# Soft-capped attention and a SoLU MLP in one kernel: scores of pairs 2 to 7 from halves split once, as 64-row tiles

## The diff under test

Pairs 2 to 5 get split halves instead of plain operands; pairs 6 and 7 are loaded once instead of twice. In both, the high and low halves of a pair's q and k lie with one head on rows 0 to 63 and the other on rows 64 to 127, and three float32r matmuls of 64 rows make a head's scores, the two heads in turn. The halves of pairs 2 to 5 lie in the part of the w_out halves that is filled later. Pairs 6 and 7 are split at slots 9, 10 and 17, 18; from pair 8 on all is as before. Some loads of w_in and w_out and the rounding of w_out move by one or two slots.

```diff
-PLAIN = PAIRS_PER_BATCH
+EARLY = 2
+LATE = 8
...
-WOUT_SLOT = [21, 25, 28, 29, 31, 33, 35, 36]
+WOUT_SLOT = [20, 24, 27, 29, 31, 33, 35, 36]
...
-def split_slot(n):
-
-    return {PLAIN: 9, PLAIN + 1: 17}.get(n, NQ * (n - 1))
+def split_slots(n):
+
+    if n < PAIRS_PER_BATCH + 2:
+        return {PAIRS_PER_BATCH: (9, 10), PAIRS_PER_BATCH + 1: (17, 18)}.get(n, (NQ * (n - 1) - 1, NQ * (n - 1)))
+    return NQ * (n - 1), NQ * (n - 1) + (1 if n < LATE else 2)
...
+        def halves(n):
+
+            j = n % 2
+            if n < PAIRS_PER_BATCH:
+                w, at = (wout_hi, wout_lo)[j], FC // 2 * DM
+                return tuple(w[:, at + i * S:at + (i + 1) * S] for i in range(4))
+            return q_mix[j][:, 0, :], q_mix[j][:, 1, :], k_hi[j][:, 0, :], k_lo[j][:, 0, :]
...
             def load_first(n):
-                if n >= 3:
+                if n >= EARLY + 3:
+                    sp.wait_ge(early_split, 2 * (n - 3 - EARLY + 1))
+                elif n >= 3:
                     sp.wait_ge(scores_done, NQ * (n - 2))
...
-                if slot in WIN_SLOT[:-1]:
-                    load_win(WIN_SLOT.index(slot) + 1)
+                if slot - 1 in WIN_SLOT[:-1]:
+                    load_win(WIN_SLOT.index(slot - 1) + 1)
+                if slot - 2 in WOUT_SLOT[:-2]:
+                    load_wout(WOUT_SLOT.index(slot - 2) + 2)
...
+            def split_first(n):
+                (q, k), (q_hi, _, k_hi_, k_lo_) = raw(n), halves(n)
...
+                settle()
+                pool.tensor_scalar(k_hi_, k, 1.0, 1.0, ALU.mult, ALU.mult).then_inc(rounded, 1)
+                pool.tensor_scalar(q_hi, q, 1.0, 1.0, ALU.mult, ALU.mult).then_inc(rounded, 1)
+                pool.wait_ge(rounded, at + 1)
+                pool.tensor_tensor(k_lo_, k, f32(k_hi_), ALU.subtract).then_inc(split, 1)
+
+            def split_second(n):
...
+                pool.wait_ge(rounded, at + 2)
+                pool.tensor_tensor(q_lo, q, f32(q_hi), ALU.subtract).then_inc(split, 1)
...
+                if i == FC // 2:
+                    pool.wait_ge(scores_done, NQ * PAIRS_PER_BATCH)
...
                 if t == 0:
-                    act.wait_ge(wout_split, FC)
+                    act.wait_ge(wout_split, FC - 1)
...
+                elif n < PAIRS_PER_BATCH and g == 0:
+                    pe.wait_ge(early_split, 2 * (n - EARLY + 1))
...
-                for e in range(2):
-                    dst = score_bank(group)[0:QT, e, 0:S]
-                    if n < PLAIN:
-                        q, k = (a[e * D:(e + 1) * D, :] for a in plain(n))
-                        last = pe.matmul(dst, k[:, keys], q, start=True, stop=True)
+                if n < LATE:
+                    if n < EARLY:
+                        q, k = raw(n)
+                        terms = ((k, q),)
                     else:
-                        q = q_mix[j][:, e, :]
+                        q_hi, q_lo, k_hi_, k_lo_ = halves(n)
+                        terms = ((k_hi_, q_lo), (k_lo_, q_hi), (k_hi_, q_hi))
+                    for i, (k, q) in enumerate(terms):
+                        for e in range(2):
+                            rows = slice(e * D, (e + 1) * D)
+                            last = pe.matmul(score_bank(group)[0:QT, e, 0:S], k[rows, keys], q[rows, :], start=(i == 0),
+                                             stop=(i == len(terms) - 1))
+                else:
+                    for e in range(2):
+                        dst, q = score_bank(group)[0:QT, e, 0:S], q_mix[j][:, e, :]
                         pe.matmul(dst, k_lo[j][:, e, keys], q, start=True, stop=False)
                         last = pe.matmul(dst, k_hi[j][:, e, keys], q, start=False, stop=True)
```

More of the change, by code:

```diff
@@ L75 @@
 WIN_SLOT = [3, 7, 11, 15, 19, 23]
-WOUT_SLOT = [21, 25, 28, 29, 31, 33, 35, 36]
-FIRST_BATCH = NQ * PLAIN + NQ
-def split_slot(n):
-    return {PLAIN: 9, PLAIN + 1: 17}.get(n, NQ * (n - 1))
+WOUT_SLOT = [20, 24, 27, 29, 31, 33, 35, 36]
+FIRST_BATCH = NQ * PAIRS_PER_BATCH + NQ
+def split_slots(n):
+    if n < PAIRS_PER_BATCH + 2:
+        return {PAIRS_PER_BATCH: (9, 10), PAIRS_PER_BATCH + 1: (17, 18)}.get(n, (NQ * (n - 1) - 1, NQ * (n - 1)))
+    return NQ * (n - 1), NQ * (n - 1) + (1 if n < LATE else 2)
 def round_of(slot):
@@ L164, in build @@
         waits_settled = sem("waits_settled")
+        early_rounded = sem("early_rounded")
+        early_split = sem("early_split")
         qk_rounded = sem("qk_rounded")
@@ L212, in x_halves, with raw @@
             return tuple(a[:, t % 2, :, :] for a in (x_hi, x_lo))
-        def plain(n):
-            return tuple(x_ring[:, 2 * (n % 3) + i, S:RING] for i in range(2))
+        def raw(n):
+            if n < PAIRS_PER_BATCH:
+                return tuple(x_ring[:, 2 * (n % 3) + i, S:RING] for i in range(2))
+            return tuple(a[n % 2][:, :] for a in (q_raw, k_raw))
+        def halves(n):
+            j = n % 2
+            if n < PAIRS_PER_BATCH:
+                w, at = (wout_hi, wout_lo)[j], FC // 2 * DM
+                return tuple(w[:, at + i * S:at + (i + 1) * S] for i in range(4))
+            return q_mix[j][:, 0, :], q_mix[j][:, 1, :], k_hi[j][:, 0, :], k_lo[j][:, 0, :]
         def lnt_of(t, g):
@@ L246, in splits_until @@
         def splits_until(n, e):
-            return 4 * (n - PLAIN) + 2 * (e + 1)
+            if n < LATE:
+                return 2 * (n - PAIRS_PER_BATCH + 1)
+            return 2 * (LATE - PAIRS_PER_BATCH) + 4 * (n - LATE) + 2 * (e + 1)
         def splits_before(slot):
-            return sum(2 * (slot > split_slot(n)) + 2 * (slot > split_slot(n) + 2) for n in range(PLAIN, PAIRS))
+            return sum((1 if n < LATE else 2) * (slot > at) for n in range(PAIRS_PER_BATCH, PAIRS)
+                       for at in split_slots(n))
         def inv_steps(n):
-            return 3 * (n + 1) + max(0, n + 1 - PLAIN)
+            return 3 * (n + 1) + max(0, n + 1 - PAIRS_PER_BATCH)
         block = ctx.enter_context(nc.Block())
@@ L261, in _, with load_first, load_once, load_twice @@
         def _(sp):
-            def load_plain(n):
-                if n >= 3:
+            def load_first(n):
+                if n >= EARLY + 3:
+                    sp.wait_ge(early_split, 2 * (n - 3 - EARLY + 1))
+                elif n >= 3:
                     sp.wait_ge(scores_done, NQ * (n - 2))
-                for dst, src in zip(plain(n), (qT, kT)):
+                for dst, src in zip(raw(n), (qT, kT)):
                     sp.dma_start(dst, src[2 * n:2 * n + 2].rearrange("h d s -> (h d) s")).then_inc(plain_in[n % 3], 16)
-            def load_qk(n, e):
-                if n > PLAIN:
-                    sp.wait_ge(qk_split, splits_until(n - 1, e))
+            def load_once(n):
+                if n >= PAIRS_PER_BATCH + 2:
+                    sp.wait_ge(qk_split, splits_until(n - 2, 1))
+                for dst, src in zip(raw(n), (qT, kT)):
+                    sp.dma_start(dst, src[2 * n:2 * n + 2].rearrange("h d s -> (h d) s")).then_inc(qk_in[n % 2], 16)
+            def load_twice(n, e):
+                sp.wait_ge(qk_split, splits_until(LATE - 2 + e if n == LATE else n - 1, e))
                 for half in range(2):
@@ L297, in _ @@
             first_k = kT[0:2].rearrange("h d s -> (h d) s")
-            sp.dma_start(plain(0)[1][:, 0:QT], first_k[:, 0:QT]).then_inc(k_first, 16)
-            sp.dma_start(plain(0)[0], qT[0:2].rearrange("h d s -> (h d) s")).then_inc(q_first, 16)
-            sp.dma_start(plain(0)[1][:, QT:S], first_k[:, QT:S]).then_inc(k_rest, 16)
+            sp.dma_start(raw(0)[1][:, 0:QT], first_k[:, 0:QT]).then_inc(k_first, 16)
+            sp.dma_start(raw(0)[0], qT[0:2].rearrange("h d s -> (h d) s")).then_inc(q_first, 16)
+            sp.dma_start(raw(0)[1][:, QT:S], first_k[:, QT:S]).then_inc(k_rest, 16)
             load_v(0)
-            load_plain(1)
+            load_first(1)
             sp.dma_start(gain_sb[:, :], gain).then_inc(gain_in, 16)
@@ L305, in _ @@
             load_v(1)
-            load_plain(2)
-            load_qk(PLAIN, 0)
-            load_qk(PLAIN, 1)
+            load_first(2)
             for slot in range(GROUPS):
@@ L314, in _ @@
                     store(OUT_1_SLOT.index(slot - 2), 1)
-                if g == 3 and n + 3 < PLAIN:
-                    load_plain(n + 3)
+                if slot - 1 in WIN_SLOT[:-1]:
+                    load_win(WIN_SLOT.index(slot - 1) + 1)
+                if slot - 2 in WOUT_SLOT[:-2]:
+                    load_wout(WOUT_SLOT.index(slot - 2) + 2)
+                if g == 3 and n + 3 < PAIRS_PER_BATCH:
+                    load_first(n + 3)
                 if g == 2 and n > 0 and n + 1 < PAIRS:
                     load_v(n + 1)
[L319 to L323, removed]
-                if slot in WIN_SLOT[:-1]:
-                    load_win(WIN_SLOT.index(slot) + 1)
+                for m in range(PAIRS_PER_BATCH, LATE):
```

(79 more changed lines are left out.)

## What the kernel has to compute

```python
# q, k, v: (4, 12, 448, 64) float32; x: (1792, 768); w_in: (768, 1024); w_out: (1024, 768)
scores = cap * tanh((q @ k.T) / sqrt(64) / cap)
attn = exp(scores - max(scores)); attn = attn / (sum(attn) + 1e-09)
x = (attn @ v)                       # heads side by side: batch*seq x 768
h = x @ w_in
e = exp(h - max(h)); solu = h * e / (sum(e) + 1e-9)
ln = (solu - mean(solu)) / sqrt(var(solu) + 1e-06) * g_ln
out = ln @ w_out
```

## Baseline

| what | value |
|---|---|
| time, median of 3 runs | 438.25 us (438.18 to 438.49) |
| time of the profiled execution | 438.09 us |
| its span | 436.3 us |
| PE busy | 425.2 us (97%) |
| PE weight loads busy | 317.6 us (73%) |
| DVE busy | 289.5 us (66%) |
| ACT busy | 254.5 us (58%) |
| GpSimd (POOL) busy | 185.0 us (42%) |

### One profiled run, no edit

The page is one execution under the profiler, slowest core; times in us unless marked ns, Lnnn a source line. Parts: engine busy times, 40 slices in busy tenths (PEclk is TensorE's granted clock), DMA queues, the critical chain, the costliest instruction groups (busy, mean ns, idle before and its releaser), DMA issues.

```text
span 436.3 us, 6051 instructions
## 1 busy us (share of the span) xinstructions
PE 425.2 (97%) x2148; PEld 317.6 (73%) x2148; DVE 289.5 (66%) x479; ACT 254.5 (58%) x291; POOL 185.0 (42%) x210
## 2 busy tenths in 40 slices
PE   8999999878999999999999999999999999999997
PEld 4333366565768768769697786976977878889997
DVE  6788899999866758548586575765675750664430
ACT  5999897847677658366474646756566521122221
POOL 3087746878763563562535608356080003220000
PEclk9999999999999999999999999999999999999999
DMA  7756432364432330322312313123210001001011
GB/s 226 193 163 206 138 127 59 96 178 146 135 92 74 113 113 13 101 84 75 99 34 81 104 57 95 55 81 104 63 42 18 18 20 38 0 0 38 18 38 54
DMA packets 25902, 36.97 MB, mean 85 GB/s; under 512 B 4368, under 2 KB 24080, under 8 KB 25872
## 3 DMA queue, kind: packets, MB, share of 16 engines
q1 hardware_dynamic: 25728, 36.59, 28.0%
q10 hardware_dynamic: 144, 0.00, 0.0%
HBM read 31.07 MB, written 5.51 MB: 84 GB/s over the span
## 4 chain that ended last, share of the span: by engine, by line
PE 85%; DVE 11%; issue 2%; ACT 1%; DMA 1%; SPq 0%; DVEq 0%; ACTq 0%
PE pv_ps L742 14%; PE out_ps L818 8%; PE h_ps L782 7%; PE out_ps L820 7%; PE out_ps L819 7%; PE h_ps L784 7%; PE h_ps L783 7%; PE s_ps L730 5%; PE s_ps L731 5%; PE s_ps L727 4%; DVE tile_sum L554 4%; PE s_ps L794 3%; DVE wout_lo L607 2%; PE pv_ps L820 1%; PE pv_ps L819 1%
## 5 line engine op out<-in xcount | busy, mean ns | idle before, releaser
L451 ACT ACTIVATE p<-s_ps,cap_sb 112x896 f32<-112x896 f32 x96 | 96.3, 1003 | 74.5 <-PE s_ps L731 66.6
L554 DVE TRANSPOSE_TENSOR_REDUCE tile_sum<-p 128x28 f32<-128x896 f32 x96 | 105.7, 1104 | 31.8 <-ACT p L457 31.5
L457 ACT ACTIVATE p<-p,cap_sb 112x896 f32<-112x896 f32 x96 | 109.1, 1137 | 3.0
L742 PE MATMUL pv_ps<-p,v 112*64 112x448 f32 x384 | 77.5, 545 | 0.0
L818 PE MATMUL out_ps<-wout_hi,lnt_lo 128*128 128x384 f32 x168 | 58.7, 350 | 0.9 <-DVE wout_lo L607 0.9
L820 PE MATMUL out_ps<-wout_hi,lnt_hi 128*128 128x384 f32 x168 | 57.3, 341 | 0.0
L819 PE MATMUL out_ps<-wout_lo,lnt_hi 128*128 128x384 f32 x168 | 57.3, 341 | 0.0
L742 PEld LDWEIGHTS pv_ps<-p,v 112*64 112x64 f32 x384 | 25.4, 136 | 42.8 <-issue 42.5
L730 PE MATMUL s_ps<-q_mix,k_lo 128*112 128x448 f32 x144 | 53.6, 372 | 2.6 <-POOL q_mix L363 2.4
L782 PE MATMUL h_ps<-win_hi,x_lo 128*128 128x512 f32 x132 | 54.8, 415 | 0.5 <-POOL x_lo L396 0.5
L731 PE MATMUL s_ps<-q_mix,k_hi 128*112 128x448 f32 x144 | 52.6, 365 | 0.0
(11 more groups left out here) (116 smaller groups left out, 671.6 us busy)
## 6 DMA issues: line engine op xcount, KB each, us to landing
q_raw<-qT SPq DMA_DIRECT2D x72, 112.0 KB, 2.6
k_raw<-kT SPq DMA_DIRECT2D x72, 112.0 KB, 2.7
v<-vP SPq DMA_DIRECT2D x48, 112.0 KB, 2.3
out<-out_rows SPq DMA_DIRECT2D x28, 192.0 KB, 1.9
solu<-w_in SPq DMA_DIRECT2D x6, 512.0 KB, 3.6
out_rows<-w_out SPq DMA_DIRECT2D x4, 384.0 KB, 3.2
wout_odd<-w_out SPq DMA_DIRECT2D x4, 384.0 KB, 3.6
x_ring<-qT SPq DMA_DIRECT2D x6, 224.0 KB, 3.3
```

What stands on the lines that cost most here:

```text
L451: act.activation(p[group % PROBS][0:QT, :, :], score_bank(group)[0:QT, :, 0:S], ACT.Tanh, scale=cap_sb[0:QT, 3:4]).then_inc(tanh_done, 1)
L457: act.activation(rows, rows, ACT.Exp, bias=cap_sb[0:QT, 4:5], scale=cap_sb[0:QT, 1:2]).then_inc(exp_done, 1)
L554: dve.tensor_reduce(tile_sum[:, g, :], p[group % PROBS][:, :, :].rearrange("p e (b j) -> p (e b) j", j=32), AX.X, ALU.add, apply_transpose ...
L742: last = pe.matmul(pv_ps[e * D:(e + 1) * D, 0:S], v[n % 2][:, e, g, :], probs[0:QT, e, :], start=(g == 0), stop=(g == NQ - 1))
```

## On the chip

New time over old: 0.9975, so close to no change.

The changed kernel takes 437.38 us, median of 12 runs (435.29 to 438.88), against 438.26 us of the kernel before (437.80 to 438.72, 12 runs). The medians differ by 0.88 us; the ratio of the two sets of runs is 0.9975, 95% interval 0.9964 to 0.9986, which is about 1.1 us and clear of noise. The forecast was 436.0 us. The profiled execution took 438.10 us (span 436.3 us, mean granted clock 0.992), so it is one of the slower ones of a kernel whose times now spread over 3.6 us, where before they spread over 0.9 us.

What follows compares the result with a forecast made beforehand. PE was taken to bound the kernel where the change acts, DVE from 56 us on. 438.25 us less 2.5 for pairs 2 to 5, plus 0.2 for GpSimd jostling with DVE, gave about 436.0 us, range 434.3 to 438.5.

Steps and rivals of the forecast that it cites:

- The early gain stays whole: From 56 us on, DVE's unchanged work and the PE-bound rest start earlier, so the 2.5 us reaches the end.
- 2.5 us: Pairs 2 to 5, PE-bound: each pair saves PE 0.8 to 1.0 us; three periods give 2.5 us.
- simply starts earlier: From 56 us on, DVE sets the pace; its work there is unchanged and moves forward with the early gain.
- should deliver in time: GpSimd, idle 10.7 us early and about 2 us a pair, fits the extra splits; 0.2 us off for jostling with DVE.
- The score group at 0.7 to 0.75 us: A new group of six fp32r matmuls for two heads takes 0.7 to 0.75 us on PE, against 0.94 us plain.
- The feared serial form (1.2 us): Two heads' matmuls do not overlap: 1.2 us a group, 442.4 us in all; slower by over 0.2% had chance 0.14.
- 0.82 us, from six weight loads at 0.14 us each: Score group's time if short matmuls each with own weights go at 0.14 us; 0.6 us if only overlapping steps count.
- 8.4 us: Period of pairs 2 to 5 after the change, from 9.26 us, just above ACT's 8.2 us.
- Pairs 6 and 7 giving nothing: Groups shrink from 0.8 to about 0.7 us, but from 56 us DVE, busy 4.86 of 5 us, sets the pace: no gain.

Runs made afterwards that it cites:

- the slots alone: Kernel before, with only the w_in and w_out loads, w_out's slots (20, 24, 27) and the eased wait of the first output copy changed: 438.32 us, ratio 1.0008.
- the kernel with one fill: Changed kernel with ten 128x128 transposes into an unused bank ahead of the last x chunk's matmuls at slot 28: 437.00 us, ratio 0.9968.

## Looking back

### Why the prediction was wrong

The change was forecast to save 2.3 us, to 436.0 us, all of it from the new scores of pairs 2 to 5. It saved 0.9 us by the medians, to 437.38 us, 1.1 us by the ratio of the runs, and hardly any of it from there.

**Main cause of the measured outcome.** While TensorE's granted clock stays up, the changed kernel is 2.2 to 2.4 us faster than the kernel before: with PE's two idle stretches filled by transposes that compute nothing it takes 435.93 us, against 438.38 us of the kernel before beside it, and 438.16 us of that kernel in its executions at full clock. Without the fills it loses 1.4 us of this in the median (437.38 us; ratios to the kernel before of 0.9975 without and 0.9943 with fills). PE idles 1.73 us to 67.7 us and 1.76 us to 97.9 us, and the granted clock then falls from the 2.4 to the 1.2 GHz level (0.53 in the 3 us from 68 us on, 0.65 in those from 98 us on). The product with v behind the second fall starts 1.66 us earlier than in the kernel before (98.89 against 100.55 us), but takes 4.92 us in place of 3.23 us, and PE's next work starts at 103.74 us against 103.71 us. Ten of the twelve executions have a mean clock below 1.000. The kernel before has a fall too, behind 2.38 us of idle time to 95.3 us, but what runs slowly there is followed by a wait for ACT, and its executions at a mean clock of 0.996 are only 0.3 us slower than those at 1.000. The prediction had no term for the clock. That missing term, 1.4 us, is as large as the distance from the forecast to the measured median. The Trainium skill, page "TensorE: Matmul & The Clock Gate", section "What's actually happening", says that the engine is throttled by default and that activity releases it, and that the number of slow matmuls at the start of one and the same kernel varies from run to run; this case shows the like in the middle of a kernel, with mean clocks of 1.000, 0.996 and 0.992 for twelve executions of one program.

**"The early gain stays whole": the step that failed.** The prediction took 2.5 us from PE's work in pairs 2 to 5, held that DVE's work from 56 us on "simply starts earlier", and carried the 2.5 us to the end. PE's three periods became only 0.85 us shorter (27.78 to 26.93 us), and it is 1.16 us ahead at slot 25 (58.09 against 59.25 us). DVE does not follow: it scales pair 5's x at 65.62 us, against 65.39 us before. From 20 to 66 us it waits 3.0 us less for ACT and PE, but 2.7 us more for w_in's rounded halves, for which GpSimd was late, and two of w_out's low halves (0.98 us each) had moved ahead of its scalings of x. With pairs 2 to 5 plain again and all else of the change kept, the kernel takes 436.85 us, no more than with them (ratios 0.9972 and 0.9975). With both idle stretches filled they are worth 0.3 us (435.93 against 436.23 us), which is not clear of noise, and in the few executions at full clock without fills 0.8 us; both are far from 2.5 us. So a lead of PE that DVE does not share was worth little here. That it also lengthens the idle time of PE behind which the clock falls is suggested and not shown: with pairs 2 to 5 plain PE idled 1.08 us in place of 1.73 us in the first stretch, and five of ten executions kept the full clock in place of two of twelve.

**GpSimd "should deliver in time".** This missed as well. PE waits 0.80 us for pair 4's split, which stands behind pair 6's in GpSimd's order, and DVE waits 2.7 us for w_in's halves. In a kernel that leaves out the low halves of pairs 2 to 5 PE's wait is gone, DVE's falls to 1.9 us, pair 5's x comes 1.26 us earlier, and the time is 435.86 us; part of this came by way of the clock, and what GpSimd's lateness costs at full clock is open. Idle time of GpSimd in the trace before was idle time behind DVE (10.7 us before its first tile of x, 1.7 to 2.7 us in each pair from then to 48 us), at fixed places of its order, and new work put elsewhere in the order does not use it: in the changed kernel it still waits 4.21 us for DVE, to 58.01 us.

**The score group at 0.7 to 0.75 us.** It takes 0.80 us. The two heads' matmuls start together, as three pairs, at 55.62, 55.91 and 56.12 us in one group, and the next matmul starts at 56.41 us: steps of 0.29, 0.21 and 0.29 us. The feared serial form (1.2 us) did not come. The prediction had also worked out 0.82 us, from six weight loads at 0.14 us each, and then discounted it; that this comes close is chance, as the steps are not six of 0.14 us but three, one near the 0.20 us of the float32r matmuls before and two that are 0.09 us longer. The Trainium skill, page "TensorE: Matmul & The Clock Gate", section "The mechanism" of its part on row and column tiling, says that matmuls in different row groups overlap; the trace agrees. With 0.80 us a pair's period is 8.68 us and not 8.4 us, which takes 0.8 us off the 2.5 us expected of three periods; the 0.80 us wait for GpSimd takes off most of the rest.

**Pairs 6 and 7 giving nothing, and the slots of w_out left out of the sum.** The prediction looked only at PE's share in pairs 6 and 7 and said nothing of w_out's slots. These two together carry the gain. In the kernel before, DVE made one low half of w_out between tile 0's statistics and its scaling, 1.13 us, and PE idled 1.51 us for that scaling. Moving w_out's slots by one removes the low half from there; with the old slots put back, the changed kernel takes 438.22 us (ratio 1.0005), and the low half and PE's wait (1.35 us) are back. But the slots alone take 438.32 us in the median, with executions from 436.58 to 441.72 us. In their trace DVE waits 1.39 us for w_out's rounding behind pair 7's long split. With pair 7 split once and in two parts, GpSimd rounds w_out 3.75 us earlier, and this wait is gone. Together, with pairs 2 to 5 plain, they give a ratio of 0.9972. Not separated is how much of the failure of the slots alone is GpSimd's and how much the clock's: none of its twelve executions kept the full clock.

The direction was right, and the size with the clock kept up, 2.2 to 2.4 us, is near the 2.3 us forecast. That is chance: the terms of the sum were others.

### What to carry to other kernels

Where one engine sets the pace from a point on, ask of a gain before that point whether this engine gets it: look at its own waits, and at the helper that feeds it, not at how far PE is ahead. A small operation that stands in a serial chain of the pacing engine (statistics, then scaling) can be worth more than 15% off the scores of four pairs (0.94 to 0.80 us a group), and whether moving it pays can depend on a second engine having been relieved. When a faster schedule leaves PE idle stretches of under 2 us on the critical path, look at the granted clock behind them and at the spread of the executions, and ask what runs while it is low; a few matmuls that compute nothing took 1.4 us off here.

### What the runs showed of the hardware that was not expected

Idle stretches of 1.73 and 1.76 us were enough for the granted clock to fall to its lower level behind them in the profiled execution, and by the mean clocks in most others. The length alone does not decide: behind 1.51 us in the kernel before (to 80.72 us), behind 1.81 us in the kernel with one fill and behind 1.85 us in that with pairs 2 to 5 plain the profiles show 1.00, and behind 2.38 us in the kernel before 0.73. Ten 128x128 float32 transposes, 1.3 us of PE's time, in each of the two stretches kept the mean clock at 0.999 or 1.000 in all six executions. What a fall costs depends on what runs in it: 0.3 us in the kernel before, well over 1 us in the changed one. GpSimd's rounding of 128x448 elements takes 0.57 us, and its subtraction 1.13 us, but in the kernel before they took up to 1.60 and 2.00 us at some places; their neighbour on DVE was not varied, so the cause is not shown.
